# Attention, expert layer and feed-forward layer: three token passes with one unit per granule, in place of two passes with two

### Which function is being tuned?

```python
# attention: B, H, S, D = 4, 8, 576, 64, causal window of 128 with a linear bias
scores = q @ k.T / sqrt(D) + bias, masked; attn = softmax(scores); x = attn @ v
# x: 2304 tokens x 512
P = exp(x @ w_gate - max)                   # 2304 x 8 experts
for _ in range(8):                          # balancing rounds
    P /= P.sum(1, keepdims=True) + 1e-09
    P /= P.sum(0, keepdims=True) + 1e-09
    P *= N / E
x2 = sum(P[:, e:e+1] * (relu(x @ w1[e]) @ w2[e]) for e in range(8))  # w1 512x1024
h = x2 @ w_in                               # 512 x 2048
out = maximum(0.01 * h, h) @ w_out          # 2048 x 512
```

### Which lines change?

The tokens go in three passes of 768 for each layer. A granule has one unit, on two blocks of 384 tokens, and six down tiles; 120 granules are worked off. The weights are therefore loaded and split 120 times; ScalarE casts them to their high parts, and GpSimd keeps the sums and the low parts. The operands of x lie in a ring of eight slots for seven operands, and each pass begins one slot further on, so that the next pass's operands are written as the present one's come free. VectorE and GpSimd make the low parts of these. The balancing steps, which had two places in a unit, have four. VectorE no longer makes sums for the second unit of the first pass within attention. Cut to its core:

```diff
+    PASSES = 3
+    TG = N // PASSES
+    NU = TG // 2
+    LU = (256, 320)
 ...
-    A11, A12, A22, S1, S2, S3, S4 = range(OPS)
+    SLOTS_X = OPS + 1
+    A11, S1, A12, S2, S4, S3, A22 = range(OPS)
 ...
+    STARTS = tuple(MOE_GRANULES * p for p in range(PASSES)) + \
+        tuple(MOE_GRANULES * PASSES + FFN_GRANULES * p for p in range(PASSES))
 ...
+        def slot(phase, op):
+            at0 = (op - phase) % SLOTS_X * 2 * NU
+            return slice(at0, at0 + 2 * NU)
 ...
+        def spread(k):
+            return isinstance(k, int) and (k <= SETTLED or any(s - 1 <= k <= s + 1 for s in STARTS))
 ...
                 g.tensor_tensor(raw(T2), raw(B22), raw(T1), ALU.subtract).then_inc(w_step, 1)
                 pool.wait_ge(w_step, base + 2)
-                g.tensor_tensor(raw(T4), raw(B21), raw(T2), ALU.subtract).then_inc(w_step, 1)
-                pool.wait_ge(w_step, base + 3)
-                g.tensor_copy(up_hi[s][:, :], stage_up[:, FG:]).then_inc(w_step, 1)
-                pool.wait_ge(w_step, base + 4)
-                for n, op in enumerate(TAKEN):
-                    part = slice(op * FG, (op + 1) * FG)
-                    last = g.tensor_tensor(up_lo[s][:, part], raw(op), up_hi[s][:, part], ALU.subtract)
-                    if n in (2, OPS - 1):
-                        last.then_inc(up_split, 1)
-
-            def split_down(n, s):
-
-                pool.wait_ge(down_ready, 16 * (n + 1))
-                g.tensor_copy(down_hi[s][:, :], stage_down[:, :]).then_inc(w_step, 1)
-                pool.wait_ge(w_step, 5 * n + 5)
+                g.tensor_tensor(raw(T4), raw(B21), raw(T2), ALU.subtract).then_inc(up_sum, 1)
+
+            def low_up(n, s):
+
+                for half, ops in enumerate(((B11, B21, B22), (T1, T2, T3, T4))):
+                    pool.wait_ge(up_cast, 2 * (n - 2) + half + 1)
+                    for op in ops:
+                        part = slice(op * FG, (op + 1) * FG)
+                        last = g.tensor_tensor(up_lo[s][:, part], raw(op), up_hi[s][:, part], ALU.subtract)
+                    last.then_inc(up_split, 1)
+
+            def low_down(n, s):
+
+                pool.wait_ge(down_cast, n - 1)
 ...
-                g.tensor_copy(down_hi[s][:, :], stage_down[:, :]).then_inc(w_step, 1)
-                pool.wait_ge(w_step, 5 * n + 5)
 ...
+                low_up(n, n % 2)
+                if n in STARTS:
+                    low_x(phase_of(n), 1)
+                if n > 2:
+                    low_down(n - 1, (n - 1) % 2)
+                if n + 1 < END:
+                    sum_up(n + 1)
+                if n in STARTS:
+                    low_x(phase_of(n), 2)
+                early = 8 if after <= PASSES else 4
+                if start - early <= n < start - early + 4:
+                    take_sum(after, n - start + early)
+                if n == start - 1:
+                    low_x(after, 0)
+            low_down(END - 1, (END - 1) % 2)
 
 ...
+                if isinstance(k, int) and point == 4 and k + 2 in STARTS:
+                    cast_x(phase_of(k + 2), A11)
+                if isinstance(k, int) and point < 4 and k + 1 in STARTS:
+                    for op in ((S1,), (A12,), (S2, S4), (S3, A22))[point]:
+                        cast_x(phase_of(k + 1), op)
 ...
+                a.activation(up_hi[1 - s][:, 0:3 * FG], stage_up[:, FG:4 * FG], ACT.Copy).then_inc(up_cast, 1)
 ...
+                act.wait_ge(up_sum, k)
+                a.activation(up_hi[1 - s][:, 3 * FG:], stage_up[:, 4 * FG:], ACT.Copy).then_inc(up_cast, 1)
 ...
+                a.activation(down_hi[s][:, :], stage_down[:, :], ACT.Copy).then_inc(down_cast, 1)
 ...
-                if last:
-                    sums(0, 2)
 ...
-                if 3 < k < 4 + ROUNDS and point == 0:
-                    column_inverses(k - 4)
-                if 3 <= k < 4 + ROUNDS and point == 3:
-                    if k == 3:
+                step = 4 * (k - 2) + point - 2
+                if 0 <= step <= 2 * ROUNDS:
+                    r = step // 2
+                    if step == 0:
                         dve.wait_ge(col_clear, 1)
                         dve.wait_ge(gate_exp, 1)
-                    else:
-                        columns_to_share(k - 4)
-                    if k < 3 + ROUNDS:
-                        rows_to_one(k - 3)
-
-            def first_lows(first, ends):
-
-                for op, of, at_cast in ((A11, x_quarter(0, 0, 0, 1), 1), (S1, x_sums(0, 0, 1), 2),
-                                        (A12, x_quarter(0, 0, 1, 1), 3), (S2, x_sums(0, 1, 1), 4),
-                                        (S4, x_sums(0, 2, 1), 5), (S3, x_sums(0, 3, 1), 6),
 ...
+                late = k in STARTS[1:]
+                phase = phase_of(k if late else k + 1)
+                op, at_cast = (((A12, 3), (S2, 4)), ((S3, 6), (A22, 7)))[late][point]
+                dve.wait_ge(x_cast, OPS * (phase - 1) + at_cast)
+                d.tensor_tensor(operand(x_lo, phase, op), x_source(phase, op), operand(x_hi, phase, op),
+                                ALU.subtract).then_inc(x_low2, 1)
 ...
                 tile(0)
                 gating(k, 0)
-                sum_11(k, u)
-                firsts(2, 3)
-                lows(k, 2)
+                sum_11(k, s)
+                low_x(k, 0)
                 tile(1)
                 turn_x2(k, 0)
-                low(k, u, 1, 0, 0, b_b)
-                sum_22(k, u)
-                sum_12(k, u)
-                firsts(3, 5)
+                low(k, s, 1, 0, 0, b_b)
+                gating(k, 1)
+                sum_22(k, s)
+                sum_12(k, s)
                 tile(2)
-                lows(k, 0)
-                low(k, u, 2, 1, 1, b_c[1 - u])
-                low(k, u, 3, 1, 0, b_c[u])
-                firsts(5, 6)
-                low(k, u, 4, 0, 1, b_a[u])
-                firsts(6, 7)
+                low(k, s, 2, 1, 1, b_c[1 - s])
+                low(k, s, 3, 1, 0, b_c[s])
+                low_x(k, 1)
                 tile(3)
+                gating(k, 2)
+                low(k, s, 4, 0, 1, b_a[s])
+                tile(4)
                 turn_x2(k, 1)
-                if u == 0:
-                    tile(4)
-                lows(k, 1)
 ...
-            def product(to, u, s, of_x, of_w, first):
-
-                n = NU[u]
+            def product(to, s, phase, of_x, of_w, first):
+
+                at_x = slot(phase, of_x).start
                 for c in range(2):
                     w = slice(of_w * FG + c * P, of_w * FG + (c + 1) * P)
-                    x = slice((of_x * 2 + c) * n, (of_x * 2 + c + 1) * n)
-                    m.matmul(to[:, 0:n], up_hi[s][:, w], x_hi[u][:, x], start=first and c == 0, stop=False,
+                    x = slice(at_x + c * NU, at_x + (c + 1) * NU)
+                    m.matmul(to[:, 0:NU], up_hi[s][:, w], x_hi[:, x], start=first and c == 0, stop=False,
                              skip_group_check=True)
-                    m.matmul(to[:, 0:n], up_hi[s][:, w], x_lo[u][:, x], start=False, stop=False, skip_group_check=True)
-                    last = m.matmul(to[:, 0:n], up_lo[s][:, w], x_hi[u][:, x], start=False, stop=c == 1,
+                    m.matmul(to[:, 0:NU], up_hi[s][:, w], x_lo[:, x], start=False, stop=False, skip_group_check=True)
+                    last = m.matmul(to[:, 0:NU], up_lo[s][:, w], x_hi[:, x], start=False, stop=c == 1,
 ...
+                    product(a_bank, s, phase, A11, B11, True).then_inc(a_done, 1)
                     pe.wait_ge(lo_done, 4 * k - 2)
-                operand_ready(k, 1)
-                product(c_bank, u, s, S1, T1, True).then_inc(c_done, 1)
-                if isinstance(k, int) and k == 0:
+                pe.wait_ge(up_split, 2 * k + 2)
+                operand_ready(k, S1)
+                product(c_bank, s, phase, S1, T1, True).then_inc(c_done, 1)
+                if zero:
                     pe.wait_ge(o_done, ITERS)
                     last_logits(0)
-                four = blocks_of(k) == 4
-                if four:
-                    tile(0)
-                operand_ready(k, 2)
-                product(b_b, u, s, A12, B21, True).then_inc(b_done, 1)
 ...
+                tiles(*((1, 2) if wide else (0, 3)))
                 pe.wait_ge(t5_copied, k + 1)
-                operand_ready(k, 4)
-                product(c_bank, u, s, S4, B22, False).then_inc(c_done, 1)
+                operand_ready(k, S4)
+                product(c_bank, s, phase, S4, B22, False).then_inc(c_done, 1)
                 pe.wait_ge(u2_copied, k + 1)
-                operand_ready(k, 5)
-                product(a_bank, u, s, S3, T3, False).then_inc(a_done, 1)
-                if isinstance(k, int) and k == 0:
+                operand_ready(k, S3)
+                product(a_bank, s, phase, S3, T3, False).then_inc(a_done, 1)
+                if zero:
                     last_logit_tiles(1).then_inc(lg_done, 1)
-                tile(2)
-                if not four:
```

(59 more changed lines are left out.)

941 lines of the change are left out of this document (421 added, 520 removed).

### Where does the old version spend its time?

The page is one execution under the profiler, slowest core; times in us unless marked ns, Lnnn a source line. Parts: engine busy times, 40 slices in busy tenths (PEclk is TensorE's granted clock), DMA queues, the critical chain, the costliest instruction groups (busy, mean ns, idle before and its releaser), DMA issues.

```text
span 2013.3 us, 36484 instructions
## 1 busy us (share of the span) xinstructions
PE 2000.2 (99%) x12576; PEld 1791.6 (89%) x12576; DVE 1229.7 (61%) x2764; ACT 625.2 (31%) x1678; POOL 1166.4 (58%) x1453
## 2 busy tenths in 40 slices
PE   8999999999999999999999999999999999999999
PEld 6788899999999999989999999999999998998998
DVE  9977856555555555566555555555555576667666
ACT  8962232222222222232222222222222243334332
POOL 4435555555566555585555666665555576667551
PEclk9999999999999999999999999999999999999999
DMA  5411111111111111115111111111111115111211
GB/s 183 130 47 53 43 47 48 43 42 42 42 52 45 48 42 42 42 48 130 56 51 42 42 42 42 52 42 52 42 42 42 42 48 136 58 44 59 73 42 48
DMA packets 79895, 113.88 MB, mean 57 GB/s; under 512 B 44352, under 2 KB 53056, under 8 KB 79808
## 3 DMA queue, kind: packets, MB, share of 16 engines
q1 hardware_dynamic: 79808, 112.76, 18.2%
HBM read 103.30 MB, written 9.44 MB: 56 GB/s over the span
## 4 chain that ended last, share of the span: by engine, by line
PE 93%; DVE 5%; ACT 1%; issue 1%; POOL 0%; ACTq 0%; DVEq 0%; POOLq 0%
PE bank L1456 16%; PE bank L1457 16%; PE bank L1458 16%; PE bank L1372 15%; PE bank L1375 15%; PE bank L1374 15%; DVE sc L854 1%; DVE sc L839 1%; ACT sc L616 1%; DVE einv L850 0%; DVE acc L938 0%; DVE esum_eps L848 0%; PE bank L1329 0%; ACT pt_sb L630 0%; DVE row_sum L958 0%
## 5 line engine op out<-in xcount | busy, mean ns | idle before, releaser
L1372 PE MATMUL bank<-x_hi,up_hi 128*128 128x256 f32 (+1 forms) x2240 | 662.6, 296 | 1.0 <-ACT t L703 0.5
L1375 PE MATMUL bank<-x_hi,up_lo 128*128 128x256 f32 (+1 forms) x2240 | 663.0, 296 | 0.0
L1374 PE MATMUL bank<-x_lo,up_hi 128*128 128x256 f32 (+1 forms) x2240 | 662.6, 296 | 0.0
L1457 PE MATMUL bank<-down_lo,hs_hi 128*128 128x512 f32 x1440 | 564.7, 392 | 0.0
L1456 PE MATMUL bank<-down_hi,hs_hi 128*128 128x512 f32 x1440 | 564.6, 392 | 0.0
L1458 PE MATMUL bank<-down_hi,hs_lo 128*128 128x512 f32 x1440 | 560.2, 389 | 0.0
L949 DVE SCALAR_TENSOR_TENSOR acc<-bank,gate,acc 128x512 f32<-128x512 f32 x495 | 371.3, 750 | 165.3 <-PE bank L1458 161.7
L1372 PEld LDWEIGHTS bank<-x_hi,up_hi 128*128 128x128 f32 x2240 | 424.5, 189 | 18.9 <-DVE bank L1062 1.6
L1374 PEld LDWEIGHTS bank<-x_lo,up_hi 128*128 128x128 f32 x2240 | 424.4, 189 | 14.2
L1375 PEld LDWEIGHTS bank<-x_hi,up_lo 128*128 128x128 f32 x2240 | 424.4, 189 | 0.0
L443 POOL TENSOR_TENSOR up_lo<-stage_up,up_hi 128x256 fp32r<-128x256 f32 x546 | 384.2, 740 | 6.3
(11 more groups left out here) (130 smaller groups left out, 1777.5 us busy)
## 6 DMA issues: line engine op xcount, KB each, us to landing
stage_up<-w_up SPq DMA_DIRECT2D x80, 512.0 KB, 3.5
stage_down<-w_down SPq DMA_DIRECT2D x80, 512.0 KB, 3.5
qk<-qk SPq DMA_DIRECT2D x15, 576.0 KB, 3.7
v_nat<-v SPq DMA_DIRECT2D x16, 320.0 KB, 2.9
x_mem<-x_turned SPq DMA_DIRECT2D x72, 64.0 KB, 2.2
xr<-x_mem SPq DMA_DIRECT2D x16, 256.0 KB, 5.0
result<-acc SPq DMA_DIRECT2D x16, 256.0 KB, 2.6
xr<-x_mem SPq DMA_DIRECT2D x4, 128.0 KB, 3.8
```

Of the source, the lines that this page charges most:

```text
L1372: m.matmul(to[:, 0:n], up_hi[s][:, w], x_hi[u][:, x], start=first and c == 0, stop=False, skip_group_check=True)
L1374: m.matmul(to[:, 0:n], up_hi[s][:, w], x_lo[u][:, x], start=False, stop=False, skip_group_check=True)
L1375: last = m.matmul(to[:, 0:n], up_lo[s][:, w], x_hi[u][:, x], start=False, stop=c == 1, skip_group_check=True)
L1457: m.matmul(to[:, :], hs_hi[u][:, h], down_lo[s][:, w], start=False, stop=False)
```

### How long did it take before?

| | |
|---|---|
| time, median of 3 | 2015.83 us (2015.62 to 2017.65) |
| the profiled execution | 2015.43 us, span 2013.3 us |
| TensorE multiplications | 2000.2 us, 99%, 12576 instructions |
| VectorE | 1229.7 us, 61% |
| ScalarE | 625.2 us, 31% |
| GpSimd | 1166.4 us, 58% |
| TensorE clock granted | 9 tenths or more in all 40 slices |
| chain that ended last | TensorE 93%, VectorE 5%, ScalarE 1% |
| VectorE, low part of hidden values (L1078) | 256 columns 421 ns, 320 columns 488 ns |
| VectorE, sums of partial products (L1056) | 256 columns 432 ns, 320 columns 500 ns |
| VectorE, weighted accumulation (L949) | 750 ns |
| ScalarE, hidden values' high part (L731, L734, L736, L739) | 256 columns 379 to 385 ns, 320 columns 433 to 438 ns |
| GpSimd, low part of weights, 256 columns (L443, L454) | 740 and 741 ns |
| GpSimd, cast of up weights (L439), of down weights (L450) | 1694 and 1038 ns |

### Faster or slower?

Slower: a run takes 0.77% more time than it did.

The changed kernel takes 2032.03 us (2029.53 to 2032.93, four runs) against 2015.72 us before: a ratio of 1.0077 with a 95% interval of 1.0059 to 1.0094, so 0.8% slower. The forecast was 2004 us, faster. The profiled execution took 2029.53 us with a span of 2027.8 us, 14.5 us more than the span before.

What follows compares the result with a forecast made beforehand. TensorE, busy for 99% of the span, was taken to bound the kernel. The terms summed as 2015.8 - 22 - 2 + 8 + 6 = 2006 us, leaned down to 2004 us, range 1995 to 2015.

Steps and rivals of the forecast that it cites:

- Gain of fewer instructions: On TensorE's path, 6720 - 5040 = 1680 fewer instructions at 0.0133 us each win 22 us; a unit becomes 15.5 us.
- End of attention: VectorE loses sums at the end of attention, a gain of about 2 us.
- Balancing: Eight balancing rounds in little over four units give VectorE about 19 us against 15.5 in three units: about 8 us of TensorE waits.
- Changes of pass: At five changes VectorE makes A22's low part just before TensorE needs it: perhaps 1 to 2 us each, about 6 in all.
- The way to a slower kernel that was named: GpSimd and ScalarE fall behind at changes of pass and in feed-forward units, 0.2 us a unit or more: 2025 us; slower 0.07.
- 2 us of leaning: The forecast leans a little below the 2006 us sum, to 2004 us, as some of the delay is absorbed.

### Why was the prediction wrong?

The forecast was 2004 us, faster by 0.6%; the kernel takes 2032 us, 0.8% slower. The main cause of the slowdown is that TensorE waits at the five changes of pass for VectorE's low part of A22, the quarter of x in a unit's last product: 2.0 to 2.6 us each time, 11.8 us in all, and 2.6 us more at two places before the last two changes. Its clock falls to 1.2 GHz behind some of these gaps. With that low part moved in front of the sums on VectorE and another to the end of its unit, and nothing else, the kernel took 2013.6 us: 18.5 us less.

The sum of the prediction was 2015.8 - 22 - 2 + 8 + 6 = 2006 us. In the profiled execution the same terms came to -11, +4.5, +3.8 and +14.4 us, and the clock, for which it had none, to +3.4. So three steps failed: the gain was put 11 us too high, the changes of pass 8 us too low, and attention had the wrong sign, 6.5 us. The balancing came 4 us cheaper than feared.

**Gain of fewer instructions: right mechanism, size off.** The prediction said that TensorE is the limit and that 1680 fewer multiplications at 0.0133 us each win 22 us. Settled work went from 80 granules of 23.52 us to 120 units of 15.57 to 15.60 us, 11 us less. The price was what start distances leave over a cost by column, and it did not follow from the distances themselves: with the prediction's own 0.118, 0.1475, 0.174 and 0.227 us a granule is 23.41 us and a unit 15.48, and 80 x 23.41 - 120 x 15.48 = 15 us. What is left over 0.41 ns a column grows with the width, from 0.015 us at 256 columns to 0.019 at 512, so three wide multiplications do not save the whole price of the fourth. Over 200 us the distances are 0.1195 us at 256 columns, 0.1465 at 320, 0.1746 at 384 and 0.2288 (before) or 0.2298 (after) at 512. Cutting multiplications of 512 columns in two cost 0.0085 us for each instruction added, which would make 14 us of 1680. Some 4 us of that are lost in the 4320 down multiplications, 0.0010 us further apart than before. With GpSimd's low parts of the weights cut to a quarter, and then the weight loads to a sixteenth, the unit stayed at 15.60 us, so neither does that; its cause is open. The Trainium skill, "TensorE: Matmul & The Clock Gate", section "Wait — 56ns, not 53.3ns?", puts the fixed cost of a multiplication at about 2.5 ns; 8.5 ns for each instruction added were measured here, so the measurement decides for this kernel.

**End of attention: wrong in sign.** The prediction let VectorE win 2 us at the end of attention by the sums that it no longer makes. Attention ended 4.5 us later. The sums went into GpSimd's share, whose operations grew from 256 to 384 columns, two for each release by VectorE; the pair (1.97 us) then ran into VectorE's operations on SBUF, and an addition of four columns took 353 ns on average in place of 265. With one such operation for each release and the last three operands done after attention, it ended at 121.0 us in place of 125.9, and the addition took 233 ns; which of the two alterations does how much was not measured. That GpSimd's operations would be wider was in the diff; what they run beside was not asked.

**Balancing: size off, mechanism wrong.** 8 us of waits were expected because VectorE would have 19 us of work in units of 15.5, in three units (3 x 3.5 us, which is 10.5 and not 8). There were four gaps of 0.95 us, 3.8 us in all, and they were made by an order: ScalarE copied the partial product u2, which TensorE needs next, only behind a wait for VectorE's sum. With u2 copied before that wait, as in the kernel before, they vanished at the same VectorE work. How long VectorE takes still counts as long as the order is the wrong one: with GpSimd's low parts of the weights cut, TensorE's idle times there fell from 0.79 to 0.41 us. Three balancing steps a unit in place of four, added to the three repairs, made the kernel 2 us slower (2006.5 against 2004.5).

**Changes of pass: mechanism right, size too small.** About 6 us were expected; 11.8 + 2.6 = 14.4 us came. The prediction saw that the low part of A22 stands behind sums and other low parts, but took perhaps 1 to 2 us for each change without adding up that queue; it was 2.0 us in the expert and 2.6 us in the feed-forward stage. Its price for the operation itself, 0.96 us, was right for an undisturbed one (0.95). Beside GpSimd's sums of the weights in SBUF it took 1.43 us at the first two changes, and in a kernel where GpSimd makes only a quarter of the weights' low parts and is idle at that moment, TensorE's gap was shorter by the same 0.48 us. Through this operation GpSimd makes about 1 us of the 14.4; the rest went when VectorE's order was changed, all but some 0.4 us at each of five places.

**The clock: not in the prediction.** The longest idle time of TensorE before the change, in the expert and feed-forward stages, is 0.5 us, and the clock does not drop there. Two stretches at 1.2 GHz in the profiled execution make 3.4 us on top of the gaps, and the other executions had a lower mean clock still. Three gaps of 2.0 us, made by hand in the kernel with A22's low part early, which has none above 1 us behind attention and a mean clock of 1.0 in all ten runs, gave a lower mean clock in seven of ten runs, with medians of 2021.5 us at 0.999 and 2022.8 at 0.998 against 2020.0 at 1.0.

**The way to a slower kernel that was named** was another: GpSimd and ScalarE falling behind in one chain. They did not. Even with the casts back on GpSimd, which is then busy for 90% of settled time, the kernel with A22's low part early took 2018.3 us, 4.7 more than without.

Put together for the profiled executions: -11 for the settled work, +4.5 for attention, +18.2 for the gaps (3.8, 11.8, 2.6) and +3.4 for the clock give +15.1 us against a measured +14.5. With the three repairs (u2 copied first, A22's low part early, GpSimd's operations single) the kernel takes 2004.53 us, 0.9943 of the time before (0.9929 to 0.9957). That this is the 2004 us of the forecast is chance: it is a gain of 11 us with next to no losses, where the forecast was a gain of 24 us less 14 of losses and 2 us of leaning.

### What carries over to other kernels?

When the busiest engine is at 99%, a change that makes it half a per cent cheaper is easily lost at the few places where the settled order of work is left, here five changes of pass out of 120 units: list the instructions of the helping engine in front of each operand there, and add their durations against the time that the limiting engine has work. Take these durations from rows with the same neighbours: the same low part took 0.95 us alone and 1.43 beside GpSimd's operations. Put what the limiting engine needs next in front of waits for third parties on every in-order queue. And read a price per instruction from a stretch of hundreds of microseconds, or from an instruction that occurs once a unit, not from start times with two decimals; and check it by multiplying out a whole unit before and after.

### What was not expected of the hardware?

- Idle times of 1.9 to 3.9 us in TensorE's work were met by a granted clock of 0.50 for about 3.4 us in some cases and not in others: two of five in the changed kernel's profile, and 9 of 26 idle times above 1.3 us in the five profiles that have them at the changes of pass. The shortest with a drop was 1.87 us; in the profile with three made gaps, of 1.87 us idle time each, there was none. The changed kernel's four runs lay 3.4 us apart, the ten of the kernel without these gaps 1.3 us.
- GpSimd's operations with two SBUF inputs go with longer VectorE operations on SBUF: 233, 265 and 353 ns for an addition of four columns, and 0.95 against 1.43 us for a subtraction of 768 columns, by what GpSimd does meanwhile. One such subtraction took 3.67 us.
- The settled unit did not move with less SBUF and DMA work beside it: 15.60 us with GpSimd at 141, 85 and 84 us in 200 and with loads at 67, 66 and 4 GB/s.
